# One of two denominator sums moved from GpSimd to VectorE in a fused kernel of token mixing and two gated feed-forward layers, with the mixing spread anew

### What is the reference?

```python
def _attn_ref(x, weight_gen):            # x (2, 4096, 192), weight_gen (2, 4096, 8, 7)
    w = weight_gen - np.max(weight_gen, axis=-1, keepdims=True)
    w = np.exp(w)
    w = w / (np.sum(w, axis=-1, keepdims=True) + 1e-09)
    ...
    out = np.einsum('bshk,bskhg->bshg', w, x_unf)   # 7 causal taps per head
    return out.reshape(B, S, D).astype(np.float32)

def _moe_ref(x, w_gate, w_val, w_out):   # 192 -> 1536 -> 192
    gate = 1.0 / (1.0 + np.exp(-(x @ w_gate)))
    val = x @ w_val
    return (gate * val @ w_out).astype(np.float32)

def _moe2_ref(x, w_in, w_out, a, b):     # 192 -> 2048 -> 192
    h = x @ w_in
    h2 = h * h
    h3 = h2 * h
    P = a[0] + a[1] * h + a[2] * h2 + a[3] * h3
    Q = 1.0 + np.abs(b[0]) * np.abs(h) + np.abs(b[1]) * h2
    g = P / (Q + 1e-06)
    return (g @ w_out).astype(np.float32)
```

### What was edited?

In each quarter GpSimd keeps the sum of the first pair's denominators, and VectorE makes that of the second (second_sum), behind the numerators. The 13 mixing steps are spread 4, 3, 3, 3 over the quarters and begin one quarter earlier; in the quarter with four, the fourth stands behind the sum. VectorE turns the mixed tokens before the quarter's last quotient instead of after it, the softmax steps are moved (0 and 1 to the quarter k % 4 == 2, the exponential to 3, steps 2 to 4 to 0, step 5 to 1), and the input window of a chunk is loaded ahead of the transfer of the tokens turned before.

```diff
--- before.py
+++ after.py
@@ -273,7 +273,8 @@
         s_t1 = sem("linear_ready")
         s_t2 = sem("quadratic_ready")
         s_t3 = sem("cubic_ready")
-        s_q = sem("denominator_ready")
+        s_q = sem("first_denominator_ready")
+        s_q_odd = sem("second_denominator_ready")
         s_inverse = sem("inverse_root_of_beta_ready")
         s_root = sem("root_of_beta_step")
         s_first_top = sem("first_part_of_unit_done_by_upper_rows")
@@ -428,9 +429,9 @@
                     load_weights(c + 1)
                 if c >= 3:
                     move_y(c - 3)
+                load_window(c)
                 if c - 1 in TURNED:
                     move_x(c - 1)
-                load_window(c)
                 if c >= 4:
                     store(c - 4)
             move_y(NCH - 3)
@@ -765,7 +766,8 @@
             def rsqrt(q):
                 if not 0 <= q < 4 * NCH:
                     return
-                act.wait_ge(s_q, 2 * q + 2)
+                act.wait_ge(s_q, q + 1)
+                act.wait_ge(s_q_odd, q + 1)
                 nc.scalar.activation(sqr(4 * q, 4), den(4 * q, 4), ACT.Abs_reciprocal_sqrt,
                                      bias=qconst[:, 0:1]).then_inc(s_rs, 1)
 
@@ -858,14 +860,13 @@
                     y_copy(k // 4 - 1)
                 rsqrt_squared(q - 1)
                 sigmoid(m + 2)
-                if k % 4 == 0:
-                    exponential(k // 4 + 2)
-                    if k // 4 - 1 not in TURNED:
-                        y_high(k // 4 - 1)
+                if k % 4 == 0 and k // 4 - 1 not in TURNED:
+                    y_high(k // 4 - 1)
                 if k % 4 == 3 and k // 4 + 1 not in TURNED:
                     x_high(k // 4 + 1)
                 if k % 4 == 3:
                     z_copy((k - 11) // 4)
+                    exponential(k // 4 + 3)
                 hidden(p)
                 hidden(p + 1)
                 if k % 4 == 2:
@@ -1081,6 +1082,10 @@
                 for n in (2 * p, 2 * p + 1):
                     quadratic(n)
                     cubic(n)
+
+            def second_sum(p):
+                dve.wait_ge(s_abs, 2 * p + 2)
+                nc.vector.tensor_tensor(den(2 * p, 2), den(2 * p, 2), sqr(2 * p, 2), ALU.add).then_inc(s_q_odd, 1)
 
             def newton_product(p):
                 if not 0 <= p < N2 // 2:
@@ -1181,21 +1186,25 @@
                 gated(m + 2)
                 if k % 4 == 3 and k // 4 + 1 in TURNED:
                     x_low(k // 4 + 1)
+                if k % 4 == 2:
+                    x_turn(k // 4 + 1)
                 quotient(p - 3)
                 if k % 4 == 0 and k // 4 - 1 not in TURNED:
                     y_low(k // 4 - 1)
+                if k % 4 == 2:
+                    soft(k // 4 + 3, 0)
+                    soft(k // 4 + 3, 1)
+                if k % 4 == 0:
+                    for step in range(2, 5):
+                        soft(k // 4 + 2, step)
                 if k % 4 == 1:
-                    for step in range(2, 6):
+                    for step in range(2 if k == OFF2 else 5, 6):
                         soft(k // 4 + 2, step)
-                if k % 4 == 2:
-                    x_turn(k // 4 + 1)
-                    soft(k // 4 + 3, 0)
-                if k % 4 == 3:
-                    if k // 4 + 1 not in TURNED:
-                        x_low(k // 4 + 1)
-                    soft(k // 4 + 3, 1)
+                if k % 4 == 3 and k // 4 + 1 not in TURNED:
+                    x_low(k // 4 + 1)
                 numerators(p)
                 numerators(p + 1)
+                second_sum(p + 1)
                 newton_product(p - 2)
                 reciprocal(p - 2)
             quotient(2 * (TAIL_AT - OFF2) - 4)
@@ -1212,6 +1221,8 @@
                 reciprocal(p - 1)
                 quotient(p - 2)
                 numerators(p + 1)
+                if p + 1 < N2 // 2:
+                    second_sum(p + 1)
                 quotient(p - 1)
 
         @block.gpsimd
@@ -1226,21 +1237,26 @@
                                     base=0, pattern=[[-1, P]], channel_multiplier=1).then_inc(s_ident, 1)
 
             def sum_of(p):
-                if not 0 <= p < N2 // 2:
-                    return
                 pool.wait_ge(s_abs, 2 * p + 2)
                 nc.gpsimd.tensor_tensor(den(2 * p, 2), den(2 * p, 2), sqr(2 * p, 2), ALU.add).then_inc(s_q, 1)
 
-            for k in range(4 * EARLY - 5, TAIL_AT):
-                c, part = divmod(k + 5, 4)
+            for k in range(4 * EARLY - 6, TAIL_AT):
+                c, part = divmod(k + 6, 4)
                 p = 2 * (k - OFF2)
                 wait(pool, s_g, p - 2)
-                for step in range(4):
-                    if c < NCH and 4 * part + step < MIXES:
-                        mix(pool, c, 4 * part + step)
-                sum_of(p)
-                sum_of(p + 1)
-            for p in range(LATE_PAIR, N2 // 2):
+                if c <= EARLY + 1:
+                    c, part = divmod(k + 5, 4)
+                    steps = range(5 * part, min(5 * part + 5, MIXES)) if c <= EARLY + 1 else range(0)
+                else:
+                    steps = range(3 * part + (part > 0), 3 * part + 3 + (part > 0))
+                for at, step in enumerate(steps):
+                    if c < NCH:
+                        mix(pool, c, step)
+                if p >= 0:
+                    sum_of(p)
+                if part == 0 and EARLY + 1 < c < NCH:
+                    mix(pool, c, 3)
+            for p in range(LATE_PAIR, N2 // 2, 2):
                 sum_of(p)
 
 
```

### Where does the old version spend its time?

The page is one execution under the profiler, slowest core; times in us unless marked ns, Lnnn a source line. Parts: engine busy times, 40 slices in busy tenths (PEclk is TensorE's granted clock), DMA queues, the critical chain, the costliest instruction groups (busy, mean ns, idle before and its releaser), DMA issues.

```text
span 1445.0 us, 31609 instructions
## 1 busy us (share of the span) xinstructions
PE 1328.8 (92%) x13368; PEld 1146.7 (79%) x13368; DVE 1219.4 (84%) x1396; ACT 1103.6 (76%) x1445; POOL 658.5 (46%) x341
## 2 busy tenths in 40 slices
PE   6899899999999999999999999999999999999877
PEld 5678788788788788888778788778878778988765
DVE  7667778898988989799898988989798898878886
ACT  3478787877878778787877878777887878879865
POOL 0545355364546446355455436436355553422221
PEclk9999999999999999999999999999999999999989
DMA  8100200102111021201102011020211101001000
GB/s 230 39 32 16 62 16 23 59 14 68 27 54 41 3 67 27 68 27 51 44 1 68 27 54 41 12 67 17 67 27 54 38 1 60 27 12 27 12 9 17
DMA packets 46926, 58.00 MB, mean 40 GB/s; under 512 B 4928, under 2 KB 35010, under 8 KB 46784
## 3 DMA queue, kind: packets, MB, share of 16 engines
q1 hardware_dynamic: 46576, 55.75, 13.2%
q10 hardware_dynamic: 144, 0.23, 0.1%
q0 software_dynamic: 64, 0.00, 0.0%
HBM read 37.87 MB, written 16.52 MB: 38 GB/s over the span
## 4 chain that ended last, share of the span: by engine, by line
issue 20%; DVE 20%; ACT 19%; PE 17%; POOL 16%; DMA 5%; SPq 2%; ACTq 0%; POOLq 0%; DVEq 0%
PE acc L536 7%; POOL mixed L909 6%; POOL work L1232 5%; DVE work L1105 5%; DVE work L1089 5%; POOL prod L904 4%; ACT u L741 3%; PE ring L461 3%; ACT work L747 3%; DVE u L1066 3%; PE ring L478 3%; DMA xt<-x_turned 3%; PE ring L466 3%; ACT work L776 3%; ACT work L769 2%
## 5 line engine op out<-in xcount | busy, mean ns | idle before, releaser
L536 PE MATMUL acc<-out_w,work 64*128 64x192 f32 x4096 | 406.1, 326 | 9.1 <-DVE work L1105 6.1
L1232 POOL TENSOR_TENSOR work<-work 128x1024 f32<-128x1024 f32 (+1 forms) x136 | 340.5, 2516 | 159.5 <-ACT work L755 159.4
L536 PEld LDWEIGHTS acc<-out_w,work 64*128 64x128 f32 x4096 | 350.5, 187 | 36.0 <-PE acc L536 8.6
L909 POOL TENSOR_TENSOR mixed<-mixed,prod 128x768 f32<-128x768 f32 (+1 forms) x90 | 160.0, 1778 | 371.7 <-DVE work L1105 368.0
L536 PE MATMUL acc<-out_w,u 64*128 64x192 f32 x3072 | 308.6, 324 | 1.2
L536 PEld LDWEIGHTS acc<-out_w,u 64*128 64x128 f32 x3072 | 263.9, 187 | 20.7 <-PE acc L536 5.1
L754 ACT ACTIVATE work<-ring,coef 128x512 f32<-128x512 f32 (+1 forms) x272 | 186.2, 685 | 91.1 <-PE ring L482 87.4
L1071 DVE TENSOR_TENSOR work<-ring,work 128x512 f32<-128x512 f32 (+1 forms) x272 | 178.5, 656 | 85.1 <-ACT work L747 84.0
L461 PE MATMUL ring<-xt,gate_w 64*128 64x512 f32 (+1 forms) x612 | 187.4, 412 | 52.0 <-DVE u L1066 39.8
L1096 DVE SCALAR_TENSOR_TENSOR work<-work 128x1024 f32<-128x1024 f32 (+1 forms) x136 | 231.4, 1702 | 2.8
L747 ACT ACTIVATE work<-ring,coef 128x512 f32<-128x512 f32 (+1 forms) x272 | 214.3, 788 | 0.0
(11 more groups left out here) (102 smaller groups left out, 2787.7 us busy)
## 6 DMA issues: line engine op xcount, KB each, us to landing
window<-in_x_dram SPq DMA_DIRECT2D x14, 960.0 KB, 5.3
out_dram<-zsb SPq DMA_DIRECT2D x15, 384.0 KB, 2.5
x_turned<-blocks SPq DMA_DIRECT2D x52, 96.0 KB, 2.0
y_turned<-y_stage SPq DMA_DIRECT2D x52, 96.0 KB, 2.0
xt<-x_turned SPq DMA_DIRECT2D x13, 256.0 KB, 2.9
xt<-x_turned SPq DMA_DIRECT2D x26, 128.0 KB, 3.2
yt<-y_turned SPq DMA_DIRECT2D x13, 256.0 KB, 2.9
yt<-y_turned SPq DMA_DIRECT2D x26, 128.0 KB, 3.0
```

The costliest lines, as they stand in the source:

```text
L536: last = nc.tensor.matmul(dst, src[rows, b * P:(b + 1) * P], w[rows, i, :], start=i == 0 and half == 0 and n == 0, stop=i == last_i and ha ...
L909: nc.gpsimd.tensor_tensor(flat, flat, prod[:, 0:n, :].rearrange("p j d -> p (j d)"), ALU.add).then_inc(s_mix, 1)
L1232: nc.gpsimd.tensor_tensor(den(2 * p, 2), den(2 * p, 2), sqr(2 * p, 2), ALU.add).then_inc(s_q, 1)
```

### How long did it take before?

| | |
|---|---|
| time, median of 3 runs | 1449.33 us (1445.68 to 1451.03) |
| the profiled execution: its time, its span | 1446.74 us, 1445.0 us |
| TensorE matmul busy | 1328.8 us, 92% |
| VectorE busy | 1219.4 us, 84% |
| ScalarE busy | 1103.6 us, 76% |
| GpSimd busy | 658.5 us, 46% |
| mean granted TensorE clock | 0.991 |
| mean DMA rate | 40 GB/s |

### Faster or slower?

New time over old: 0.9521, so faster.

The changed kernel takes 1379.67 us (median of 4 runs, 1378.86 to 1380.74) against 1449.91 us before (4 runs); the ratio is 0.9521 with a 95% interval of 0.9500 to 0.9542.

A forecast was written before the change was run, and what follows sets the result against it. TensorE was taken to bound the steady part, losing at most 68.5 us waiting for VectorE to release banks; 55% of that, 37 us, off 1449 us gave 1412 us, range 1393 to 1440 us.

The forecast's parts named there:

- 4 to 5 us by which GpSimd was to end earlier: In a quarter that mixed four steps, GpSimd, now mixing three and summing once, should end some 4 to 5 us earlier.
- 55% of 68.5 us, 37 us: Share of TensorE's steady-part waits for VectorE expected to be saved, giving 1449 - 37 = 1412 us.
- 70 to 95 us of VectorE's time freed: VectorE's total saving, from 1.5 to 2 us in about 48 of 64 quarters; exceeds TensorE's waits, which cap it.
- the turn and the softmax steps that stand before a gated product: VectorE steps said to remain ahead of a gated product; one reason for taking 55% of 68.5 us.
- the cap of 68.5 us: Most to be had from TensorE's steady-part waits on VectorE: 58.1 us behind the gated product, 10.4 us behind the cubic.
- 1.5 to 2 us for each of 48 quarters: VectorE's saving per quarter: most of 3.7 us disturbance lost, 0.5 to 1 us left, a sum of about 1.2 us added.
- The strongest way to the other side: VectorE's added 64 x 1.2 us find no relief; a quarter loses some 0.3 us more, about 1468 us; slower 0.08.

### Why was the prediction right in direction and too small?

**The limit was read rightly for the most part.** The forecast said that TensorE bounds the kernel and loses time waiting for VectorE's gated product, which is late as GpSimd's sums hold up VectorE's Newton steps. That holds. Before, the pair of Newton steps took 6.2 us beside GpSimd's sums and 2.5 us free of them; after, it takes 2.4 us everywhere in the steady part, and TensorE's waits there went from 57.1 us (48.0 behind the gated product, 9.1 behind the cubic, 252 to 1192 us) to 0.6 us (252 to 1109 us). Putting GpSimd steps back beside the Newton steps, with ScalarE's root not waiting for them, made the changed kernel 152 us slower. The limit was not read in full: one of the waits, 1.32 us a chunk, ran through ScalarE, which waited for the turned tokens to come back from DRAM (35.5 us from 160 to 1330 us before, 1.8 us from 160 to 1270 us after). The Trainium skill says in "SBUF — State Buffer", section "Who interferes with whom", that a VectorE instruction with two SBUF inputs contends with a GpSimd instruction that reads SBUF, and that one with at most one SBUF input, outside the 2-port modes, does not. The traces agree: numerator steps, which read one operand from PSUM, took 0.68 to 0.75 us beside GpSimd's mixing, as they do without it.

**The main cause is the schedule, above all the even mixing; the move of the sum comes second.** The forecast took the sum and one mixing step fewer together, and 3.3 us of the 4 to 5 us by which GpSimd was to end earlier came from the sum. With the sum moved alone the kernel took 1429.06 us, 18 us less; with everything but the sum it took 1391.33 us, 56 us less. In time per chunk of 512 tokens (86.25 us before, 79.52 us after) the sum alone saved 2.6 us, of which the end of the kernel gave part back, and everything but the sum 5.0 us. Undoing only the spread of the mixing in that second kernel (4, 4, 4, 1, all ahead of the sums, for 4, 3, 3, 3 with the fourth behind them) brought it to 1432.81 us, so the even spread is worth about 3.4 us of its 5.0 us a chunk. What counts is when GpSimd's last step ends against the start of VectorE's Newton steps. With four mixing steps (6.6 us) ahead of them the two sums cover both Newton steps in two quarters of a chunk; with three, they cover one, and a quarter has slack for that. Moving the sum took a further 1.7 us a chunk off (81.24 to 79.52 us). The lumped softmax steps, undone alone in the kernel without the sum's move, are worth 5 to 7 us. The remaining 1.0 us or so a chunk belongs to the earlier start of the mixing, the earlier turn and the moved window load together. None of them was undone alone, and that the wait through ScalarE went by the earlier turn is read from the trace, not shown by a run. ScalarE's root does not explain the gain: with everything but the sum it waited for 9.0 us (252 to 1109 us), in the changed kernel, which is faster, for 24.5 us.

**The step of the forecast that failed is the term "55% of 68.5 us, 37 us".** It has two faults. First, the share. The forecast had 70 to 95 us of VectorE's time freed, more than the waits, and still took off almost half, for the turn and the softmax steps that stand before a gated product. In fact next to nothing is left of the waits in the steady part, since the change takes these two away as well: before, TensorE waited 1.32 us a chunk in the quarter after the turn and 0.82 us behind the softmax steps. The forecast named them as what stays, though the diff moves them.

Second, the cap of 68.5 us "at most" was too low: even the net gain is 70 us. A chunk got 86.25 - 79.52 = 6.7 us shorter, while the listed matmul waits of one chunk add up to 5.3 us (1.32 + 1.72 + 1.23 + 0.82 + 0.20). Over the twelve chunks TensorE's idle time fell by 4.8 us a chunk, from 65.5 to 7.6 us, and the time that its matmuls are busy by 1.9 us a chunk, from 969.4 to 946.7 us, for 9680 and 9670 matmuls. Part of the 1.9 us is that a matmul behind a wait is recorded longer (0.49 us against a median of 0.39); the rest was not taken apart. So a wait in the row of matmuls is not all that it costs. The Trainium skill says in "Perfetto Trace Analysis", section "Identifying the Most-Contended Engine", that matmul busy time is not a good measure of how close TensorE is to its roofline, and weight-load busy time is a better one. This trace agrees in so far as matmul busy time fell from 1328.8 to 1311.5 us for the same 13368 matmuls, while weight loads kept 1146.7 and 1147.2 us.

**The freed VectorE time was itself put too high, and the gain did not go by it.** The forecast took 1.5 to 2 us for each of 48 quarters, from the 6.2 us of one quarter. In the chunk of that quarter the pairs took 6.2, 5.7, 4.6 and 2.5 us. Over the twelve chunks the Newton steps and VectorE's new sums together took 34 us less, 2.9 us a chunk where the forecast has 4.5 to 6 us, and less than the 5.3 us of TensorE's waits. The waits went all the same: whether a gated product comes late goes by what stands ahead of it in its own quarter and by the slack there, not by VectorE's total.

**The forecast did not look at the end.** Where GpSimd has no mixing left, its two sums were harmless before, and VectorE's sum only delays ScalarE's root, by 2 us a quarter. That gave back some 13 us of the 81 us saved in the twelve chunks. With the second sum back on GpSimd there the kernel took 1366.62 us.

**The strongest way to the other side did not come about.** It was that VectorE's added sums, 64 x 1.2 us, find no relief. With the sum alone moved that is partly what happened: VectorE's own sum was held up in two quarters with four mixing steps (2.88 us instead of 1.22 in the one shown), and the gain was 18 us only. With the even mixing GpSimd's sum ended 0.1 to 0.6 us before VectorE's began.

### What carries over to other kernels?

Before work is moved from one engine to another to end a conflict, see when the conflicting steps run: the same steps with one mixing step fewer ahead of them cost little, and spreading an uneven background task over the loop gave more than the move did. Do not take the matmul waits in a trace as all that can be had, and read the weight loads' waits beside them: here, from 252 us to the last turn or so, those fell from 100.5 to 22.4 us, where the matmul waits had only 57.1 us to lose. Follow a wait past the engine that it is put down to: one of VectorE's here was ScalarE's, and that a transfer's. A remedy for a conflict should be kept to the stretch that has the conflict.

### What did the hardware show beyond that?

TensorE's granted clock fell at the end of the changed kernel, between its full level of 2.4 GHz and 1.2 GHz. Its windows (span of the window, busy us of PE, PEld, DVE, ACT, POOL, then the clock):

```profile
1256.00:1260.00 4.00, 2.27 (x34) 2.00 (x30) 3.96 (x5) 2.31 (x2) 0.00 (x0) 1.00 0.00 0
1260.00:1264.00 4.00, 3.10 (x30) 2.71 (x32) 3.88 (x6) 3.97 (x4) 0.00 (x0) 0.73 0.01 2
1264.00:1268.00 4.00, 4.00 (x24) 3.21 (x22) 1.95 (x3) 0.75 (x2) 0.00 (x0) 0.50 0.02 4
```

It had been busy for 2.27 of 4 us in the window before the fall and for 3.10 us in that of the fall, and did 24 matmuls in the 4 us at 0.50. With the second sum back on GpSimd the clock stayed at 1.00 in every 4 us window from 1228 to 1288 us. From the last turn to the end its mean was 0.94 over 269 us in the changed kernel and 0.96 over 256 us with the sum back. By these means the changed kernel lost some 6 us more to the clock, an estimate and an upper one, since TensorE is not the limit all of that time. So part of the 13 us at the end may be the clock's; that the root's delay set its fall off fits the two kernels but was not tested by itself.

The other thing is the way in which the two engines hold each other up. In the kernel before, GpSimd's pair of sums took 5.70 us beside VectorE's Newton steps and 2 x 2.4 us without them, while each Newton step grew from 1.2 to about 3 us. The times fit engines that take turns, step by step, each waiting out the whole of the other's step: 2.4 + 1.2 + 2.4 + 1.2 = 7.2 us laid end to end (an estimate), and 6.8 us measured from the start of the first sum (703.40 us) to the end of the second Newton step (706.89 + 3.30 us).
